# The first batch's attention as a doubled-buffered pipeline, its VectorE operations regrouped, and the channel weights split during the first mixing

### What is the reference?

```python
# B=4, H=8, S=768, D=48: gated linear attention
f = 1 / (1 + exp(-f_logit)); state = 0
for t in range(S):
    state = f[t, :, None] * state + outer(k[t], v[t])
    y[t] = q[t] @ state
x = y as (B, S, 384)
# token and channel mixing
u = x + (relu(x.T @ w_tok1) @ w_tok2).T         # 768 -> 256 -> 768
z = u + relu(u @ w_ch1) @ w_ch2                  # 384 -> 1536 -> 384
# gated feed-forward with a convolution of 3 taps over the sequence
h = relu(z @ w_in)                               # 384 -> 1024
c = sum_k conv_w[k] * h[t + k - 1]
out = (h * sigmoid(c)) @ w_out
```

### What does the change do?

In the first batch, chunks alternate between two sets of decay, p, and attn buffers and among three of k and q. The first decay of each chunk's product is no longer copied out and cleared by VectorE: ScalarE writes the other decays and puts the first one straight into the scan's second operand. The state is kept without its zero blocks, updated by VectorE in two operations instead of four, and ScalarE copies it into the block form for TensorE. Scores come ahead of the transposes of k, q is scaled ahead of k. The verdict has fewer operations. Of the eight mixing pieces one is split wholly before the mixing, one is rounded before it and finished in it, and six are split during it; w_ch1 comes in column blocks so that its pieces are needed one after another. All low parts of these pieces are made on VectorE.

```diff
@@ layout and buffers
+        decay_2 = sb("decay_2", [P, NPR * P + 1], F32, doubles)
+        p_sb_2 = sb("p_sb_2", [P, NPR, P], F32, doubles)
+        k_raw_2 = sb("k_raw_2", [P, NPR, P], F32, doubles)
+        q_sc_2 = sb("q_sc_2", [P, NPR, P], F32, doubles)
+        attn_2 = [sb(f"attn_2{i}", [P, NPR, P], F32, doubles) for i in range(2)]
...
-            for kt in range(KD):
-                yield cut(w_ch1, w_ch1_hl, kt, kt + 1)
             for ft in range(0, FC, 4):
+                yield columns(w_ch1, w_ch1_hl, ft, ft + 4)
                 yield cut(w_ch2, w_ch2_hl, ft, ft + 4)
...
+            SLOTS[3 * c + 1].append(("ends", c))
+            if c + 1 < NCH:
+                SLOTS[3 * c + 6].append(("blocks", c))
...
+        WEIGHT_SLOTS = {1: 2, 2: 3, 4: 4, 7: 5}
@@ GpSimd, scale
+                wait(pool, y_done, g - 2 if is_first(b) else g - 1)
+                wait(pool, q_here[c % 2], here)
+                wait(pool, products, g + 1)
+                pool.tensor_tensor(q_of(b, c)[:, :, :], q_raw[c % 2][:, :, :], p_of(b, c)[:, :, :],
+                                   ALU.mult).then_inc(q_scaled, 1)
                 wait(pool, k_here[c % 2], here)
                 wait(pool, inverses, g + 1)
                 pool.tensor_tensor(k, k, inv_p[:, :, :], ALU.mult).then_inc(k_scaled, 1)
@@ TensorE
-                if n == 0:
-                    pe.wait_ge(even_lo, NEVEN)
-                    pe.wait_ge(odd_lo, NEVEN)
+                if half == 0 and f % 4 == 0:
+                    pe.wait_ge(even_lo, f // 4 + 2)
...
+            slot(0, "scores", 0)
+            for c in range(NCH):
+                if c + 1 < NCH:
+                    slot(0, "scores", c + 1)
+                slot(0, "kv", c)
+                slot(0, "out", c)
+            slot(0, "count", 0)
@@ ScalarE
-                    act.activation(decay[:, 0:NPR * P], flat(f_raw[c % 2]), ACT.Sigmoid).then_inc(decays, 1)
+                    act.activation(decay_of(b, c)[:, 0:NPR * P].rearrange("p (a t) -> p a t", a=NPR)[:, :, 1:P],
+                                   f_raw[c % 2][:, :, 1:P], ACT.Sigmoid).then_inc(decays, 1)
+                    wait(act, products, g)
+                    act.activation(edges_of(b)[0][:, :, 0], f_raw[c % 2][:, :, 0], ACT.Sigmoid).then_inc(begun, 1)
+                if what == "ends":
+                    wait(act, products, g + 1)
+                    act.activation(p_ends[:, c, :], p_of(b, c)[:, :, P - 1], ACT.Copy).then_inc(ends_kept, 1)
+                if what == "blocks":
+                    wait(act, y_done, g + 1)
+                    wait(act, states, NKV * b + c + 1)
+                    for h, head in enumerate(ROW_HALVES):
+                        act.activation(state_blocks[head, :, h * D:(h + 1) * D], state[head, :, :],
+                                       ACT.Copy).then_inc(blocks_set, 1)
@@ VectorE, out
-                            for h in range(2):
-                                dve.tensor_tensor(to[h], kv[h], to[h], ALU.add).then_inc(state_sum, 1)
...
-                        for h in range(2):
-                            ins = dve.tensor_tensor(to[h], kv[h], scale[h], ALU.mult)
+                    if c:
+                        dve.tensor_tensor(kv, kv, state[:, :, :], ALU.add).then_inc(state_sum, 1)
+                        wait(dve, state_sum, (NKV - 1) * b + c)
+                    wait(dve, blocks_set, 2 * m)
+                    dve.tensor_tensor(state[:, :, :], kv, p_ends[:, c, :].unsqueeze(2).to_broadcast([P, NPR, D]),
+                                      ALU.mult).then_inc(states, 1)
@@ VectorE, the first batch
-            for stage_ in PROLOGUE:
-                slot(0, *stage_)
+            slot(0, "decays", 0)
+            slot(0, "decays", 1)
+            for c in range(NCH):
+                slot(0, "scores", c)
+                if c + 2 < NCH:
+                    slot(0, "decays", c + 2)
+                if c:
+                    slot(0, "out", c - 1)
+            slot(0, "judge_p", 0)
+            rest_of_weights(0)
+            slot(0, "judge_y", 0)
+            slot(0, "flag", 0)
@@ VectorE, mixed
+                if is_first(b):
+                    rest_of_weights(1)
+                    rest_of_weights(2)
...
+                    if i == 1 and is_first(b):
+                        rest_of_weights(3)
...
+                    if is_first(b) and n in WEIGHT_SLOTS:
+                        rest_of_weights(WEIGHT_SLOTS[n] + 2)
```

More of the change, by code:

```diff
@@ L87, in build @@
         x_full = sb("x_full", [P, NCH, DM], F32, early)
-        h1_hl = [sb(f"h1_{x}", [P, TK, DM], F32R, early) for x in "hl"]
+        tokens_only = ExitStack()
+        h1_hl = [sb(f"h1_{x}", [P, TK, DM], F32R, tokens_only) for x in "hl"]
+        h1_end = nc.sbuf_base
+        tokens_only.close()
+        attn = [sb(f"attn{i}", [P, NPR, P], F32, early) for i in range(2)]
+        state = sb("state", [P, NPR, D], F32, early)
+        sb("unused_h1", [P, (h1_end - nc.sbuf_base) // 4], F32, early)
         f_raw = [sb(f"f_raw{i}", [P, NPR, P], F32, early) for i in range(2)]
@@ L99, in build @@
         decay = sb("decay", [P, NPR * P + 1], F32, early)
-        p_min = sb("p_min", [P, NPR], F32, early)
+        p_ends = sb("p_ends", [P, NCH, NPR], F32, early)
         y_sum = sb("y_sum", [P, NCH], F32, early)
-        state = sb("state", [P, NPR, 2 * D], F32, early)
-        verdict = sb("verdict", [P, 4], F32, early)
+        state_blocks = sb("state_blocks", [P, NPR, 2 * D], F32, early)
+        verdict = sb("verdict", [P, NCH + 2], F32, early)
         fast_ok = sb("fast_ok", [1, 1], I32, early)
@@ L227, in build, with decay_of, p_of, k_of @@
             SLOTS[3 * c].append(("decays", c))
-        VERDICT = (("judge", 0), ("count", 0), ("flag", 0))
-        for n, stage_ in zip(range(NIT - 3, NIT), VERDICT):
-            SLOTS[n].append(stage_)
[L233 to L239, removed]
+            SLOTS[3 * c + 1].append(("ends", c))
+            if c + 1 < NCH:
+                SLOTS[3 * c + 6].append(("blocks", c))
+        VERDICT = (("judge_p", 0), ("judge_y", 0), ("count", 0), ("flag", 0))
+        for n, stage_ in zip((NIT - 4, NIT - 3, NIT - 2, NIT - 1), VERDICT):
+            SLOTS[n].append(stage_)
+        WEIGHT_SLOTS = {1: 2, 2: 3, 4: 4, 7: 5}
         def is_first(b):
             return isinstance(b, int) and b == 0
-        def kt_bank(b):
+        def decay_of(b, c):
+            return decay_2 if is_first(b) and c % 2 else decay
+        def p_of(b, c):
+            return p_sb_2 if is_first(b) and c % 2 else p_sb
+        def k_of(b, c):
+            return (k_raw + [k_raw_2])[c % 3] if is_first(b) else k_raw[c % 2]
+        def q_of(b, c):
+            return (q_sc + [q_sc_2])[c % 3] if is_first(b) else q_sc[c % 2]
+        def attn_of(b, c):
+            return attn_2 if is_first(b) and c % 2 else attn
+        def edges_of(b):
+            if is_first(b):
+                return [t[:, :].rearrange("p (a t) -> p a t", a=NPR) for t in mix[3:5]]
+            return starts, ends
+        def kv_bank(b):
             return mix[2] if is_first(b) else at0
-        def kv_bank(b, c):
-            return mix[3] if is_first(b) and c % 2 else at0
         def y_bank(b, c):
@@ L256, in _, with half_loads, f_load, k_load @@
         def _(sp):
-            def chunk_loads(b, c):
[L258 to L263, removed]
-                    for h in range(2):
-                        sp.dma_start(tile[c % 2][h * HP:h * HP + D, :, :],
-                                     x[b, h::2, :, at].rearrange("a d t -> d a t")).then_inc(here[c % 2], 16)
+            def half_loads(x, tile, here, b, c):
+                at = slice(c * P, (c + 1) * P)
+                for h in range(2):
+                    sp.dma_start(tile[h * HP:h * HP + D, :, :],
+                                 x[b, h::2, :, at].rearrange("a d t -> d a t")).then_inc(here[c % 2], 16)
+            def f_load(b, c):
+                wait(sp, begun, NCH * b + c - 1)
+                sp.sem_inc(passed, 1)
+                half_loads(f_t, f_raw[c % 2], f_here, b, c)
+            def k_load(b, c):
+                if is_first(b):
+                    wait(sp, k_here[c % 2], 32 * (c // 2))
+                    wait(sp, scores, c - 2)
+                    wait(sp, kr_t, c - 2)
+                else:
+                    wait(sp, scores, NCH * b + c - 1)
+                    sp.sem_inc(passed, 1)
+                    wait(sp, kr_t, NKV * b + max(c - 1, 0))
+                sp.sem_inc(passed, 1)
+                half_loads(k_t, k_of(b, c), k_here, b, c)
+            def q_load(b, c):
+                wait(sp, q_scaled, NCH * b + c - 1)
+                sp.sem_inc(passed, 1)
+                half_loads(q_t, q_raw[c % 2], q_here, b, c)
+            def chunk_loads(b, c):
+                f_load(b, c)
+                k_load(b, c)
+                q_load(b, c)
             def values_load(b, c):
@@ L272, in values_load, with weight_load @@
```

(126 more changed lines are left out.)

137 lines of the change are left out of this document (58 added, 79 removed).

### What does the profiler show before the change?

One profiled execution on the slowest core, in us unless ns is written; L12 is line 12 of the kernel. 1 busy time (PEld: TensorE's weight loads), 2 busy tenths in 40 slices (PEclk: granted clock), 3 DMA queues, 4 the chain that ended last, 5 costly groups with the idle time before them and its releaser, 6 DMA issues.

```text
span 725.8 us, 13281 instructions
## 1 busy us (share of the span) xinstructions
PE 673.0 (93%) x5120; PEld 650.8 (90%) x5120; DVE 401.8 (55%) x698; ACT 223.1 (31%) x418; POOL 154.6 (21%) x135
## 2 busy tenths in 40 slices
PE   2765799999999999989999999999989999999996
PEld 1654699999999999989998999999989999999996
DVE  5897154583345565135457232131496777776874
ACT  1442122322222232122223222121244443543542
POOL 2555313132211324012115122425100000000000
PEclk9955799999999999999999999999999999999999
DMA  4675211230142121051222026311100403200101
GB/s 120 215 177 149 38 33 46 66 99 2 38 127 61 49 68 55 2 156 33 67 66 77 2 94 232 133 54 55 39 28 14 183 1 115 82 1 1 65 1 65
DMA packets 51026, 52.82 MB, mean 73 GB/s; under 512 B 4272, under 2 KB 46512, under 8 KB 50960
## 3 DMA queue, kind: packets, MB, share of 16 engines
q1 hardware_dynamic: 50048, 48.78, 22.2%
q0 software_dynamic: 912, 3.16, 1.4%
HBM read 37.76 MB, written 14.16 MB: 72 GB/s over the span
## 4 chain that ended last, share of the span: by engine, by line
PE 83%; DVE 8%; issue 3%; DMA 2%; ACT 2%; POOL 2%; DVEq 0%; SPq 0%; POOLq 0%; ACTq 0%
PE bank L445 72%; PE bank L472 3%; PE bank L494 3%; PE bank L501 1%; DVE p_sb L832 1%; PE bank L483 1%; PE bank L461 1%; PE bank L530 1%; DMA stage<-in_moe_w_ch 1%; DVE attn L858 1%; DVE state L878 1%; DMA v_nat<-in_v_rows 1%; DVE w_ch_l L883 1%; DVE conv_acc L1020 1%; DVE inv_p L839 1%
## 5 line engine op out<-in xcount | busy, mean ns | idle before, releaser
L957 DVE SCALAR_TENSOR_TENSOR h_l<-bank,h_h 128x384 fp32r<-128x384 f32 x96 | 53.1, 556 | 164.0 <-ACT h_h L741 163.9
L741 ACT ACTIVATE h_h<-bank 128x384 fp32r<-128x384 f32 x96 | 47.2, 491 | 239.4 <-PE bank L445 239.4
L445 PE MATMUL bank<-h_h,w_ch_h 128*128 128x384 f32 x288 | 100.7, 350 | 0.0
L445 PE MATMUL bank<-h_h,w_ch_l 128*128 128x384 f32 x288 | 96.6, 336 | 0.0
L445 PE MATMUL bank<-u_h,w_ch_l 128*128 128x384 f32 x288 | 96.3, 335 | 0.0
L445 PE MATMUL bank<-u_h,w_ch_h 128*128 128x384 f32 x288 | 96.2, 334 | 0.0
L445 PE MATMUL bank<-u_l,w_ch_h 128*128 128x384 f32 x288 | 96.2, 334 | 0.0
L373 POOL TENSOR_TENSOR k_raw<-k_raw,inv_p 128x512 f32<-128x512 f32 x24 | 30.9, 1286 | 220.3 <-DVE inv_p L839 220.3
L445 PE MATMUL bank<-w_out_h,g_h 128*128 128x384 f32 x192 | 64.4, 335 | 3.2 <-ACT g_h L802 3.2
L1020 DVE SCALAR_TENSOR_TENSOR conv_acc<-h_sb,conv_sb,conv_acc 128x768 f32<-128x768 f32 x64 | 65.2, 1019 | 2.3
L445 PE MATMUL bank<-h_l,w_ch_h 128*128 128x384 f32 x288 | 65.4, 334 | 0.0
(11 more groups left out here) (110 smaller groups left out, 1222.3 us busy)
## 6 DMA issues: line engine op xcount, KB each, us to landing
f_raw<-in_f_t SPq DMA_DIRECT2D x48, 96.0 KB, 2.7
k_raw<-in_k_t SPq DMA_DIRECT2D x48, 96.0 KB, 2.4
q_raw<-in_q_t SPq DMA_DIRECT2D x48, 96.0 KB, 2.6
v_nat<-in_v_rows SPq DMA_DIRECT2D x24, 192.0 KB, 2.8
stage<-in_moe_w_ch SPq DMA_DIRECT2D x6, 768.0 KB, 4.7
z_scratch_h<-stage SPq DMA_DIRECT2D x24, 192.0 KB, 1.9
z_scratch_l<-z_out SPq DMA_DIRECT2D x24, 192.0 KB, 1.9
z_h<-z_scratch_h SPq DMA_DIRECT2D x4, 1152.0 KB, 6.0
```

The lines of the kernel that those rows point to most:

```text
L445: mm = pe.matmul(dst, stationary(a), moving(c), start=start and n == 0, stop=stop and n == len(parts_) - 1, **kw)
L741: act.activation(h2_hl[0][n % 2][:, :], mix[3 + n % 2][:, 0:HALF], ACT.Relu).then_inc(h2_hi, 1)
L957: dve.scalar_tensor_tensor(h2_hl[1][n % 2][:, :], mix[3 + n % 2][:, 0:HALF], 0.0, h2_hl[0][n % 2][:, :].bitcast(F32), ALU.max, ALU.subtrac ...
```

### How long did it take before?

| what | value |
|---|---|
| time, median of 3 runs | 728.95 us (728.38 to 729.12) |
| the profiled execution's own time, its span | 727.55 us, 725.8 us |
| TensorE busy over the span | 673.0 us (93%) |
| VectorE, ScalarE, GpSimd busy over the span | 55%, 31%, 21% |
| first 80 us: TensorE busy in 0 to 20, 20 to 40, 40 to 60, 60 to 80 us | 4.3, 15.6, 11.8, 9.7 us |
| the same for VectorE | 11.0, 17.7, 19.2, 9.3 us |
| granted TensorE clock in 5 us stretches from 35 to 75 us | 0.64, 0.67, 0.67, 0.50, 0.50, 0.63, 0.72, 0.50 |
| split of a weight piece on VectorE (L883), 0 to 82 us, one of w_ch | 3.8 us (1.8 to 4.9) |
| chain of waits from 75 to 240 us | L445 74.1%, DVE state L878 1.3%, p_sb L832 0.7%, attn L858 0.7% |

### What was predicted before the run?

The prediction took a serial loop of waits in the first batch's attention as the bound: 728.95 - 18.3 (earlier token mixing) - 3 (state update) + 1 (moved splits) = 708.6, say 708 us, range 700 to 715.

### What happened to the run time?

Faster: a run takes 5.1% less time than it did.

The kernel went from 728.8 to 692.22 us (median of 4 runs, 691.42 to 694.87); the ratio is 0.9493, 95% interval 0.9475 to 0.9511. The prediction was 708 us with a range of 700 to 715, so the direction held and the size did not: 36.6 us instead of 20.8. The profiled execution of the changed kernel took 694.87 us (span 692.3), the other three 691.42 to 692.52.

The account below looks back on a forecast made before the run.

Parts of the forecast that it names:

- the serial loop: First batch's attention: decay, two scans, k scaled, scores and mask in series leave TensorE 20.6 us of waits.
- scans running two chunks ahead: First batch's attention: second buffers let scans lead, TensorE at about 7 us per chunk becomes the limit; mixing starts 18.3 us earlier.
- six of the eight splits: Weight splits moved from the first attention into the first mixing, costing perhaps 1 us there.
- The way to a slower kernel: First mixing: moved splits delay low parts and weight loads, some 4 us at each of six, giving 733 us; slower 0.03.
- 3 (bubbles): First attention: about 3 us of TensorE idle time while the pipeline fills.
- up to 7 us more: If the denser stream lifts the granted clock, small products shrink and up to 7 us are gained beyond the forecast.
- TensorE as the limit throughout: First attention after the change: TensorE about 7 us per chunk, against about 5 on VectorE and 3.6 on GpSimd.
- the shorter state update: Later batches: state update of two VectorE operations plus two ScalarE copies, worth perhaps 3 us.

### Why the forecast had the direction right and the gain too small

**The main cause of the measured gain, 728.8 to 692.2 us: the first attention stopped leaving TensorE idle, and because of that TensorE stayed at its higher clock level for most of it (from 18.7 us to the end at 39.7).** The attention shrank from 62.4 to 29.3 us. Waits inside it fell from 22.8 to 3.7 us (19.1), and the time at work from 39.6 to 25.6 us (14.0) for the same products: 16 score products take 2.08 us at the low level and 1.16 at the high one. With a start 0.6 us earlier and a verdict 0.2 shorter, the first token product comes at 44.16 instead of 77.98 us, and the gated part starts 34.0 us earlier. The medians differ by 36.6 us; the profiled execution of the changed kernel was 2.9 us above the median of its three siblings, and that of the kernel before 1.2 us below its median, which covers the remainder of 2.6 us.

**Right: the serial loop was the limit.** The forecast read 20.6 us of waits between TensorE's first and last work, and held that scans running two chunks ahead with second buffers would close them. They closed, from 22.8 to 3.7 us. Without the second buffers, with all the rest of the change in place, the kernel took 712.7 us, and waits of 2.6 us ahead of the scores were back at four chunks.

**Right: the weight splits had to leave the attention, and cost almost nothing in the mixing.** The forecast moved six of the eight splits into the first mixing and allowed 1 us for it. With the eight pieces split before the mixing again and the buffers kept, the kernel took 721.3 us, with the attention ending at 60.0 instead of 39.7 us and the verdict waiting behind the last splits. From the first token product to the gated part the two kernels need 436.1 and 437.8 us, and a third, with the splits in the mixing and the first scores made twice, 436.0 us, so the cost is too small to see; no wait of TensorE in the mixing is put down to a split. The way to a slower kernel that the forecast named, six splits at 4 us each, did not happen.

**Wrong: the sum took TensorE's work at the durations of the trace before.** It wrote 10.6 (start) + 41.7 (all products of the first attention, as that trace has them) + 3 (bubbles) = 55.3 us for the end of the attention; 39.70 was measured. Of the 15.6 us, 14.0 are the clock (39.6 to 25.6 us of work), 2.1 are overlap that was counted twice (the groups' busy times add up to 41.7 us, the time in which TensorE was at work is 39.6), 0.2 are the earlier start, and the bubbles were 3.7 instead of 3, 0.7 the other way. The forecast named the clock as a gain of "up to 7 us more" and left it out of the likeliest case. The sign was there to read: in the kernel before, the same score products took 2.08 us in the lone first attention, while beside the mixing they were much shorter (a mean of 285 ns per product from 90 to 230 us, against 437 ns in the first attention), and the granted clock there read 0.50 to 0.72 from 35 to 75 us and 1.00 from 85 us on. So the row of the first attention was almost wholly a price at the low level and not the price of the work.

**What the clock is worth depends on what else limits.** With the old serial order and filler products that held the clock up, the kernel gained only 4.9 us (725.9 against 730.8), the attention ending 2.8 us earlier. In the changed kernel, score products made twice (10.7 us more of TensorE's time, with the clock low until 31 us) moved the end of the attention by 8.4 us, so TensorE limits it as soon as its work takes longer; but with the clock up from the very first chunk its length fell only from 29.3 to 27.7 us. The changed kernel is already past the point where TensorE alone sets the pace: from 20.3 us on, the chain that ended last goes through a load of decays of 6.5 us, a scan, and two roundings of token weights on ScalarE, 1.5 us each, ahead of the state's copies. The forecast had TensorE as the limit throughout; in this chain it is so from 13.9 to 19.4 us, while the clock was low, and hardly after. An estimate of the clock's share: at the low level the 39.6 us of work with some 1 us of waits from 10.4 us on would have ended at about 51 us, 11 us later than measured. So of the 33.8 us about 11 need the clock, and the other 23 need the waits closed. The two are not independent. The change without its moved splits (ratio 0.9886) gains 1.1%, and without its second buffers (0.975) 2.5%; the sum is 3.6%, though it holds the new operations and the new order twice, and the whole change gains 5.1%. In either part the work of the attention stays at 35.1 us, because the waits that it leaves bring the clock down again.

**Near: the later batches.** The forecast gave the shorter state update 3 us. The three waits of TensorE for it, 2.2 us in all, are gone. Against that the token products ran at the low clock for 5 us instead of 3, which cost 1.1 us by the first transposes of x behind them. From the first token product to the gated part, 438.0 became 437.8 us.

**Left open.** Why the rise came when it did: 8.3 us after the first product in the changed kernel, 20.5 us after it with the scores made twice, and in the kernel before only at or after the end of a dense stretch of 13.1 us. Nor were the new VectorE operations, the order of scores and transposes and the shorter verdict tried apart from the rest.

### What carries over to other kernels?

A duration on TensorE belongs to a clock level: before it goes into a sum, look for the same instruction where the engine is kept full, and if the change closes the engine's waits, price the work at both levels. Closing waits can pay twice, and the second payment needs nearly all of them closed: here the whole change gained 36.6 us with 3.7 us of waits left, and two versions with 13.2 and 14.4 us left gained 18.1 and 9.5. Once the clock is up, the next limit may be near, here a load and ScalarE, so the second price is a bound and not the forecast.

### What did the runs show of the hardware?

- The low level can last long although TensorE is at work. With score products made twice, TensorE worked from 10.39 to about 31 us with 0.43 us of idle time and still took 3.79 us for 32 products; in the kernel before it worked from 19.93 to 33.03 us with gaps of 0.1 us at most, and all products had their long durations to the end. At the start of the token mixing the rise came after 3 us in the kernel before (from 77.98 to 80.9) and 5 us in the changed one (from 44.16 to 49.1). The Trainium skill, TensorE: Matmul & The Clock Gate, section "What's actually happening", has the low level as the default that activity releases; the traces agree: the first products of the attention took 2.08 us for 16 where nothing ran ahead of them, and the first 6 filler products put into the kernel before (12 records) took 6.91 us where later sets of 6 took 4.14.
- What went before a fall: waits of 1.61 and 0.99 us with the first scores between them (fillers ahead of the first scores, low again at 13.1 us), 2.83 us (all pieces split first, low at 26.8 us), 2.78 us (fillers in the kernel before, low at 50.1 us), and the 2.46 us of the verdict in the changed kernel (low from 42.5 us). With waits of at most 1.18 us the clock stayed up to the end of the attention in the changed kernel and with fillers that held it up from the start.
- The granted clock of a profile says nothing before its first change. The list of changes in the trace begins with the rise, in the changed kernel at about 18.7 us and in the kernel before at about 33.0, and the views print 1.00 for all that lies ahead. So they read 1.00 for the changed kernel from 10 to 18 us, where the same products took the 2.08 us of the low level; durations have to be read beside it:

```profile
14.00:15.00 1.00, 1.00 (x10) 1.00 (x12) 0.96 (x2) 0.25 (x2) 0.00 (x0) 1.00 0.87 215
```

  (A stretch of 1 us of the changed kernel: length, then busy time and instructions of TensorE, its weight loads, VectorE, ScalarE and GpSimd; then the granted clock, DMA share and GB/s.) The same page of the Trainium skill, section "Seeing it yourself", warns that such records are unreliable. Here the changes that the trace does hold agree with the durations, as at 18.7 us; only what stands ahead of the first one misleads.
- TensorE stood once per trace, in the third token mixing, with nothing to wait for: 1.9 us in the kernel before, 2.42 in the changed one, 5.37 with fillers ahead of its first scores. The granted clock was low afterwards, from 278.1 to 281.5 us in the changed kernel. What the engine waited for stays open; it is enough to hide a gain of 1 to 3 us elsewhere.
